# Feed-forward of an attention block: two passes of 768 tokens in halves of 384, against three passes of 512

## The edit

The feed-forward runs three times over spans of 512 tokens instead of twice over 768. The heads are read in another order, so that the tokens of both batches lie side by side in `x_high` and `x_low` and a span can cross from one batch to the other. Up, mid and in products move 512 columns and are done once per chunk; mix has 4 tiles of tokens. All weights are loaded and cut three times. PE now runs in products of chunk f and then mix of chunk f - 2, with four `g` buffers; on DVE the last subtraction of a chunk (`g_low`) comes before the next chunk's clamp. Up sums alternate between banks 0 to 2 and banks 3 to 5 by chunk; before the first chunk of a span PE waits until the four output tiles of the span before are copied out of PSUM.

```diff
+    SPAN = 512
+    SPANS = BATCH * S // SPAN
+    OWN = SPAN // P
+    OWNERS = 4
...
-        ("h_high", [P, UP_CHUNKS, S], F32R),
-        ("h_low", [P, UP_CHUNKS, S], F32R),
-        ("y_high", [P, MID_CHUNKS, S], F32R),
-        ("y_low", [P, MID_CHUNKS, S], F32R),
-        *[(f"g_high{i}", [P, S], F32R) for i in range(3)],
-        *[(f"g_low{i}", [P, S], F32R) for i in range(3)],
-        ("work_a", [P, 2, HALF], F32),
-        ("work_b", [P, 2, HALF], F32),
-        ("work_c", [P, 2, HALF], F32),
-        ("staged", [P, TILES, D_OUT], F32),
+        ("h_high", [P, UP_CHUNKS, SPAN], F32R),
+        ("h_low", [P, UP_CHUNKS, SPAN], F32R),
+        ("y_high", [P, MID_CHUNKS, SPAN], F32R),
+        ("y_low", [P, MID_CHUNKS, SPAN], F32R),
+        *[(f"g_high{i}", [P, SPAN], F32R) for i in range(OWNERS)],
+        *[(f"g_low{i}", [P, SPAN], F32R) for i in range(OWNERS)],
+        ("work_a", [P, 2, SPAN], F32),
+        ("work_b", [P, 2, SPAN], F32),
+        ("work_c", [P, 2, SPAN], F32),
+        ("staged", [P, OWN, D_OUT], F32),
...
-    def side_bank(j):
-        return bank[:, 6 + j, 0:HALF]
-
-    def second_bank(j):
-        return bank[:, 4 + j, 0:HALF]
-
+    def side_bank(n):
+        return bank[:, 6 + n, 0:SPAN]
+
+    x_tokens, x_rest = (x[:, :, :].rearrange("p (d b) s -> p d (b s)", b=BATCH) for x in (x_high, x_low))
+    out_tiles = out.rearrange("b t p o -> (b t) p o")
...
+        def source(h):
+            return DC * BATCH * ((h // 2) % BATCH) + 2 * (h // (2 * BATCH)) + h % 2
...
+        with sp.Fori(1, DC) as d:
             for n in two:
-                prepare(2 * pair + n, n, True)
+                prepare(4 * d + n, n, 2 * d + n, 2 * d + (DC * BATCH - 2 + n))
+            for n in two:
+                prepare(4 * d + (2 + n), n, 2 * d + (DC * BATCH + n), 2 * d + n)
...
-            with sp.Fori(0, FF_CHUNKS - 1, 2) as c:
-                for n in two:
-                    load_ring(w_in, c + n, c + (UP_CHUNKS + MID_CHUNKS + n), n)
-                    sp.wait_ge(x_low_ready, PAIRS + 2)
-                    load_last(c + n, n)
+            first_in = UP_CHUNKS + MID_CHUNKS
+            for n in two:
+                load_ring(w_in, n, first_in + n, n)
+            sp.wait_ge(x_low_ready, PAIRS + 2)
+            load_last(0, 0)
+            with sp.Fori(2, FF_CHUNKS - 1, 2) as c:
+                for n in two:
+                    load_ring(w_in, c + n, c + (first_in + n), n)
+                    load_last(c + (n - 1), 1 - n)
+            load_last(FF_CHUNKS - 1, 1)
...
-        with pool.Fori(0, BATCH) as b:
+        with pool.Fori(0, SPANS) as b:
             def cut_ring(c, at, cols, n):
                 pool.wait_ge(ring_loaded[n], (16 * STREAMED // 2) * b + 8 * (c - n) + (8 * at + 16))
-                pool.wait_ge(chunk_summed[1], STREAMED * b + c + (at + 1))
+                pool.wait_ge(chunk_summed, STREAMED * b + c + (at + 1))
                 pool.wait_ge(ring_low_ready, STREAMED * b + c + (at + 2))
                 gate(2)
                 nc.gpsimd.tensor_scalar(ring_high[n][:, 0:cols], ring_raw[n][:, 0:cols], 1.0, 1.0,
@@ -438,7 +450,7 @@
 
             def cut_last(c, n):
                 pool.wait_ge(last_loaded[n], 8 * FF_CHUNKS * b + 8 * (c - n) + 16)
-                pool.wait_ge(mixed, FF_CHUNKS * b + c + 1)
+                pool.wait_ge(mixed, FF_CHUNKS * b + c + OWNERS)
                 pool.wait_ge(last_low_ready, FF_CHUNKS * b + c + 2)
                 gate(3)
                 nc.gpsimd.tensor_scalar(out_high[n][:, :], out_raw[n][:, :], 1.0, 1.0,
@@ -454,15 +466,14 @@
                 for n in two:
                     cut_ring(c + n, UP_CHUNKS, MID_COLS, n)
             before = UP_CHUNKS + MID_CHUNKS
-            cut_ring(0, before, IN_COLS, 0)
+            for n in two:
+                cut_ring(n, before, IN_COLS, n)
             with pool.Fori(0, FF_CHUNKS - 3, 2) as c:
-                cut_ring(c + 1, before, IN_COLS, 1)
-                cut_last(c, 0)
-                cut_ring(c + 2, before, IN_COLS, 0)
-                cut_last(c + 1, 1)
-            cut_ring(FF_CHUNKS - 1, before, IN_COLS, 1)
-            cut_last(FF_CHUNKS - 2, 0)
-            cut_last(FF_CHUNKS - 1, 1)
+                for n in two:
+                    cut_ring(c + (2 + n), before, IN_COLS, n)
+                    cut_last(c + n, n)
+            for n in two:
+                cut_last(FF_CHUNKS - 2 + n, n)
...
-        with act.Fori(0, BATCH) as b:
-            with act.Fori(0, UP_CHUNKS) as c:
-                for j in two:
-                    act.wait_ge(chunk_summed[j], STREAMED * b + c + 3)
-                    nc.scalar.activation(work_a[:, j, :], bank[:, 3 * j, 0:HALF], ACT.Copy).then_inc(up_copied, 1)
-                    act.wait_ge(sums_free[j], SUMS_USES * b + c + 2)
-                    high_of(h_high[:, bass.ds(c, 1), j * HALF:(j + 1) * HALF].rearrange("p a q -> p (a q)"),
-                            work_c[:, j, :]).then_inc(h_high_ready, 1)
+        with act.Fori(0, SPANS) as b:
+            with act.Fori(0, UP_CHUNKS - 1, 2) as c:
+                for n in two:
+                    act.wait_ge(chunk_summed, STREAMED * b + c + (n + 3))
+                    nc.scalar.activation(work_a[:, n, :], bank[:, 3 * n, 0:SPAN], ACT.Copy).then_inc(up_copied, 1)
+                    act.wait_ge(sums_free, UP_CHUNKS * b + c + (n + 3))
+                    high_of(h_high[:, bass.ds(c + n, 1), :].rearrange("p a q -> p (a q)"),
+                            work_c[:, n, :]).then_inc(h_high_ready, 1)
             with act.Fori(0, MID_CHUNKS - 1, 2) as c:
                 for n in two:
-                    for j in two:
-                        act.wait_ge(chunk_summed[j], STREAMED * b + c + (UP_CHUNKS + n + 3))
-                        high_of(y_high[:, bass.ds(c + n, 1), j * HALF:(j + 1) * HALF].rearrange("p a q -> p (a q)"),
-                                bank[:, 3 * j + n, 0:HALF]).then_inc(y_high_ready, 1)
-            def gate_hidden(c, n, own, summed_in=side_bank):
-
-                unit = 2 * FF_CHUNKS * b + 2 * c + 2 * n
-                for j in two:
-
-                    act.wait_ge(clamped, unit + (j + 1))
-                    nc.scalar.activation(work_b[:, j, :], summed_in(j), ACT.Relu,
-                                         bias=minus_one[:, :]).then_inc(side_free[j], 1)
-                    nc.scalar.activation(work_a[:, j, :], work_a[:, j, :], ACT.Square, bias=one_half[:, :],
+                    act.wait_ge(chunk_summed, STREAMED * b + c + (UP_CHUNKS + n + 3))
+                    high_of(y_high[:, bass.ds(c + n, 1), :].rearrange("p a q -> p (a q)"),
+                            bank[:, 3 * n, 0:SPAN]).then_inc(y_high_ready, 1)
+            with act.Fori(0, FF_CHUNKS - OWNERS + 1, OWNERS) as c:
+                for own in range(OWNERS):
+                    n, unit = own % 2, FF_CHUNKS * b + c + own
+                    act.wait_ge(clamped, unit + 1)
+                    nc.scalar.activation(work_b[:, n, :], side_bank(n), ACT.Relu,
+                                         bias=minus_one[:, :]).then_inc(side_free, 1)
+                    nc.scalar.activation(work_a[:, n, :], work_a[:, n, :], ACT.Square, bias=one_half[:, :],
                                          scale=0.5).then_inc(squared, 1)
-                    if j == 0 and own < 2:
-                        act.wait_ge(mixed, FF_CHUNKS * b + c + (n + 1))
-                    act.wait_ge(g_ready, unit + (j + 1))
-                    high_of(g_high[own][:, j * HALF:(j + 1) * HALF], work_c[:, j, :]).then_inc(g_high_ready, 1)
-
-            gate_hidden(0, 0, 0)
-            gate_hidden(0, 1, 1, second_bank)
-            with act.Fori(2, FF_CHUNKS - 3, 2) as c:
-                for n in two:
-                    gate_hidden(c, n, n)
-            gate_hidden(FF_CHUNKS - 2, 0, 0)
-            gate_hidden(FF_CHUNKS - 2, 1, 2)
-
-            act.wait_ge(out_stored, 16 * TILES * b + 16 * TILES)
-            for t in range(GROUP):
-                act.wait_ge(out_summed, (TILES - 1) * b + (t + 1))
-                nc.scalar.activation(staged[:, t, :], bank[:, t, 0:D_OUT], ACT.Copy).then_inc(sums_free[0], 1)
-            for t in range(TILES):
-
-                act.wait_ge(sums_free[t // GROUP], SUMS_USES * b + (UP_CHUNKS + t % GROUP + 2))
-                act.dma_start(out[bass.ds(b, 1), t].rearrange("a p o -> (a p) o"),
+                    act.wait_ge(mixed, unit + 2)
+                    act.wait_ge(g_ready, unit + 1)
+                    high_of(g_high[own][:, :], work_c[:, n, :]).then_inc(g_high_ready, 1)
+
+            act.wait_ge(out_stored, 16 * OWN * b + 16 * OWN)
+            for t in two:
+                act.wait_ge(out_summed, (OWN - 1) * b + (t + 1))
+                nc.scalar.activation(staged[:, t, :], bank[:, t, 0:D_OUT], ACT.Copy).then_inc(out_copied[0], 1)
+            for t in range(OWN):
+
+                act.wait_ge(out_copied[t // 2], 2 * b + (t % 2 + 2))
```

(246 more changed lines are left out.)

6 lines of the change are left out of this document (1 added, 5 removed).

## The computation

```python
x = attention(q, k, v, proj)                       # (1536, 512): softmax where the hash buckets of q and k agree
h = maximum(maximum(x @ w1, x @ w2), x @ w3)       # "up": 512 -> 768
y = h @ moe_w_out                                  # "mid": 768 -> 512
u = y @ w_in                                       # "in": 512 -> 2048
g = where(u >= 1, u, where(u <= -1, 0, (u + 1) ** 2 / 4))
out = g @ w_out                                    # "mix": 2048 -> 512
```

## The kernel as it stood

| | before |
|---|---|
| median of three runs | 720.2 us (719.46 to 720.52) |
| profiled execution, its own time | 721.19 us |
| its span | 719.4 us |
| PE busy | 700.6 us, 97% |
| PE weight load (PEld) busy | 602.7 us, 84% |
| DVE busy | 402.9 us, 56% |
| ACT busy | 315.3 us, 44% |
| POOL busy | 400.4 us, 56% |
| chain that ended last, share of PE | 83% |
| mean bandwidth | 81 GB/s |

### Profiler output for the unedited kernel

How to read it: one execution, slowest core, us unless ns; L and a number is a source line. 1 busy time by engine, 2 the same in 40 slices (tenths; PEclk the granted TensorE clock), 3 DMA queues, 4 the chain that set the end, 5 groups by cost and what they waited for, 6 DMA issues and landing times.

```text
span 719.4 us, 12506 instructions
## 1 busy us (share of the span) xinstructions
PE 700.6 (97%) x3988; PEld 602.7 (84%) x3988; DVE 402.9 (56%) x728; ACT 315.3 (44%) x614; POOL 400.4 (56%) x457
## 2 busy tenths in 40 slices
PE   6799999999999899999999999999999999999997
PEld 4666666676666599999999999989999999999996
DVE  5788998998988443532354444433452245444443
ACT  5777777787776411111343333431111134334332
POOL 4676877877776823514664554463341465554541
PEclk9899999999999999999999999999999999999999
DMA  7235334433512212011121112324111213112202
GB/s 231 82 96 160 94 92 126 140 92 94 147 51 101 63 47 78 22 44 55 71 89 58 58 58 76 115 74 141 46 28 38 71 53 87 58 58 63 82 15 87
DMA packets 25115, 58.30 MB, mean 81 GB/s; under 512 B 3476, under 2 KB 5524, under 8 KB 25096
## 3 DMA queue, kind: packets, MB, share of 16 engines
q1 hardware_dynamic: 23368, 54.92, 25.3%
q10 hardware_dynamic: 1728, 3.15, 1.2%
HBM read 51.40 MB, written 3.15 MB: 76 GB/s over the span
## 4 chain that ended last, share of the span: by engine, by line
PE 83%; POOL 6%; DVE 6%; issue 3%; DMA 1%; ACT 1%; SPq 0%; POOLq 0%; DVEq 0%
PE bank L912 22%; PE bank L914 22%; PE bank L913 22%; PE bank L851 6%; PE bank L837 5%; POOL weights L390 4%; PE bank L868 3%; PE bank L871 3%; DVE minus_max L701 2%; POOL k_mask L376 1%; DVE pt L667 1%; DVE k_mask L657 1%; PE bank L824 1%; POOL gate_cell L350 0%; DMA both_raw<-k_t 0%
## 5 line engine op out<-in xcount | busy, mean ns | idle before, releaser
L350 POOL TENSOR_TENSOR gate_cell<-identity 1x1 f32<-1x1 f32 x145 | 28.8, 198 | 290.8 <-PE bank L914 236.5
L435 POOL TENSOR_TENSOR ring_low<-ring_raw,ring_high 128x512 fp32r<-128x512 f32 (+2 forms) x52 | 106.9, 2055 | 4.3
L701 DVE TENSOR_REDUCE minus_max<-bank 128x1 f32<-128x768 f32 x96 | 91.7, 955 | 23.7 <-PE bank L871 22.5
L503 ACT ACTIVATE weights<-bank,minus_max 128x768 f32<-128x768 f32 x96 | 86.5, 902 | 41.6 <-DVE minus_max L701 40.3
L912 PE MATMUL bank<-x_high,ring_high 128*128 x288 | 96.3, 334 | 0.0
L914 PE MATMUL bank<-x_high,ring_low 128*128 x288 | 96.2, 334 | 0.0
L913 PE MATMUL bank<-x_low,ring_high 128*128 x288 | 96.2, 334 | 0.0
L390 POOL TENSOR_SCALAR weights<-weights,row_inv,row_uniform 128x768 f32<-128x768 f32 x96 | 92.9, 974 | 0.0
L837 PE MATMUL bank<-identity,weights 128*128 128x128 f32 x576 | 83.7, 280 | 5.5 <-POOL weights L390 2.3
L914 PE MATMUL bank<-y_high,ring_low 128*128 128x384 f32 x256 | 86.2, 337 | 0.0
L913 PE MATMUL bank<-y_low,ring_high 128*128 128x384 f32 x256 | 86.2, 337 | 0.0
(11 more groups left out here) (94 smaller groups left out, 1338.6 us busy)
## 6 DMA issues: line engine op xcount, KB each, us to landing
ring_raw<-w_up SPq DMA_DIRECT2D x12, 768.0 KB, 4.4
ring_raw<-w_in SPq DMA_DIRECT2D x32, 256.0 KB, 2.7
out_raw<-w_out SPq DMA_DIRECT2D x32, 256.0 KB, 2.6
q_raw<-q_t SPq DMA_DIRECT2D x16, 384.0 KB, 4.6
k_raw<-k_t SPq DMA_DIRECT2D x16, 384.0 KB, 5.5
both_raw<-q_t SPq DMA_DIRECT2D x16, 192.0 KB, 3.3
both_raw<-k_t SPq DMA_DIRECT2D x16, 192.0 KB, 3.5
v_raw<-v_r SPq DMA_DIRECT2D x16, 192.0 KB, 2.4
```

Of the source, the lines that this page charges most:

```text
L435: nc.gpsimd.tensor_tensor(ring_low[n][:, 0:cols], ring_raw[n][:, 0:cols], ring_high[n][:, 0:cols].bitcast(F32), ALU.subtract).then_inc(rin ...
L503: nc.scalar.activation(weights[:, i, :].rearrange("p (j k) -> p j k", j=2), bank[:, 2 * (i % 2):2 * (i % 2) + 2, 0:HALF], ACT.Exp, bias=mi ...
L701: nc.vector.tensor_reduce(minus_max[:, s:s + 1], bank[:, 2 * (i % 2):2 * (i % 2) + 2, 0:HALF], AX.XY, ALU.max, negate=True).then_inc(max_r ...
```

## A guess before measuring

The prediction took PE to bound the feed-forward, so only its work and new waits count: 720.2 - 4.7 (wider matmuls) + 4.8 (between spans) + 1.8 (end of up) = 722.1; it predicted 721.9 us, range 717.2 to 728.0.

## Timing with the edit

New time over old: 1.010, so slower.

The change made the kernel slower: 727.77 us (median of 4 runs, 725.83 to 729.07) against 719.88 us (median of 4 runs of the kernel before, 719.46 to 720.52), a ratio of 1.010 with an interval of 1.0088 to 1.0111.

The account below looks back on a forecast made before the run.

Parts of the forecast that it names:

- two new waits: PE waits between spans, 4.8 us over two boundaries, and at the end of the up products, 1.8 us over three.
- each of two boundaries: Between spans, PE waits 2.2 to 2.7 us for the cut of the first up chunk; 4.8 us in all.
- each end of the up products: After the last up sum, h takes about 4.0 us against 3.4 us of matmuls not needing it: 0.6 us, three times.
- the gate's chain: In and mix part: an estimated 4.2 us per chunk plus collisions with POOL, against 5.5 us of PE; should fit.
- the gain of the wider matmuls: Feed-forward: 1920 matmuls of 384 columns, 332.7 us, become 1440 of 512, about 328.0 us; a gain of 4.7 us.
- The rival: First cut of a span hidden, h chain nearly so: 716.5 us; faster by over 0.2% had chance 0.2.

## Looking back

### Why the prediction was right on the direction and short on the size

The forecast was 721.9 us with a range of 717.2 to 728.0 and a chance of 0.52 of slower. The time is 727.8, which is 7.9 us slower, where 1.7 were forecast from the prediction's own 720.2 (its sum, 722.1, has 1.9). The direction came out, and two new waits had the right place and size. That the time still lies in the range, 0.2 us below its end, is luck: no term of the prediction stood for the part that brought it there.

**The main cause of the loss.** Between two spans PE stands still 2.43 and 2.45 us, 4.9 us in all, until GpSimd has cut the first chunk of up weights. Behind six of nine such pauses traced in this kernel and its variants PE also came back at 1.2 GHz, and the up stage behind took 1.6 us longer. That such a pause costs this is shown apart from the change: the kernel before with one pause of 2.8 us put in lost 4.3 us; its trace has 2.84 in the pause and 1.57 in the stage behind it. With the change's pauses broken up into shorter ones (the cut done earlier), no stage ran slow in the trace, the clocks of all four executions were at 0.992 to 0.995, and the kernel took 724.2 us.

**Right: the waits.** The prediction gave 2.2 to 2.7 us for each of two boundaries, from a cut of 5.2 us behind the last `w_out` chunk that keeps its length while the two mixes beside it lose 2.7 us. They took 2.43 and 2.45. Two small errors nearly cancel in this: GpSimd's operation just ahead of that cut, `out_low`, took 1.77 us instead of 1.29, and PE came to its end 0.3 us later because of a short wait before the last mix. The prediction gave 0.6 us for each end of the up products; they took 0.53. The Trainium skill ("SBUF — State Buffer", section "SBUF: two separate sides") says that VectorE and GpSimd exclude each other for a whole instruction where they use the port pair they share. The trace agrees: `out_low`, 1.3 us nearly everywhere, takes 1.77 at the boundary beside VectorE's `g_low`, and `g_low`, 0.69 us alone, lasted 3.15 us beside the early cut.

**Right: the gate's chain fits.** The prediction took the work of VectorE and ScalarE on a chunk of g to fit into PE's 5.5 us. They kept up with 5.54 us per chunk, and PE waited for them in no steady part.

**Missed: the clock.** The sum had a wait cost its own length, and nothing for what comes behind it. No pause of PE stood in the feed-forward before, but the trace before did hold one of this length, in the ramp of the attention: PE stood 2.26 us for a DMA and then ran at the lower level for some 6 us. The first block is a line of the timeline (start, duration, instruction, the wait before it), the second has a row for each 2 us (busy us and count of PE, PEld, DVE, ACT and POOL, then the granted clock, the DMA share and GB/s).

```profile
22.63 0.98 PE L868 MATMUL bank<-k_mask,q_mask 128*128 128x384 f32 x2 [2.26 <-DMA q_mask<-k_mask]
```

```profile
22.00:24.00 2.00, 1.37 (x4) 1.35 (x5) 0.55 (x1) 1.42 (x3) 2.00 (x3) 0.50 0.83 223
24.00:26.00 2.00, 2.00 (x10) 1.96 (x9) 1.40 (x2) 1.17 (x3) 2.00 (x2) 0.50 0.97 338
26.00:28.00 2.00, 2.00 (x9) 1.58 (x7) 1.08 (x2) 1.10 (x3) 0.65 (x1) 0.50 0.42 128
```

Around it PE is also only partly busy, so it prices no spell in the feed-forward, but it is a sign that there can be one. (In the page before, the second of the 40 slices has PE at seven tenths and the granted clock at eight; the feed-forward is where PE is full without a gap.) Over nine pauses of 2.4 to 2.8 us between passes, in five traces, the clock fell behind six and stayed at 2.4 GHz behind three. In the traced execution of the changed kernel it fell behind neither. Its other three executions are 1.5, 3.3 and 2.4 us longer at clocks of 0.990, 0.988 and 0.988. Traces of variants of this kernel had 1.7 us more at 0.990 with one spell and 3.0 us more at 0.988 with two, so one or two spells of 1.6 us fit. They were not traced, so there it is inferred and not shown, and a part of the spread can lie in the first 40 us. The Trainium skill ("TensorE: Matmul & The Clock Gate", section "HAM oscillation — how this bites in real kernels") describes matmuls that start cold again behind a wait. The traces here agree in kind, for single pauses from 2.4 us on.

**Mis-sized: the gain of the wider matmuls.** The step said that 1920 matmuls of 384 columns, 332.7 us, become 1440 of 512 for 328.0, a gain of 4.7. It took the cost of a mix matmul (0.228 us) for all. Up came out a little better, at 226.8 ns. But mid takes 234.2 ns and in 233.8, so that 1440 matmuls take 332.3 us. The old ones take 334.2 us when mid and in are counted with their own 176.6 and 173.9 ns rather than up's 173.3. The gain is 1.9 us. Where the 7 ns come from is open. They don't hang on the place of the operands (moved by 32 bytes: 233.3 ns), hardly on the moving operand (x in place of y: 231.5 ns, and the mix beside it slower by as much), and not on the number of chunks or waits (every product done twice: 234.2 ns). They don't follow the other engines' activity either: in the trace a mid matmul takes 234.3 ns beside a busy GpSimd and 233.8 beside an idle one, and 234.2 and 234.1 beside VectorE. The Trainium skill ("TensorE: Matmul & The Clock Gate", section "Wait — 56ns, not 53.3ns?") has 215.7 ns for 512 columns back to back at the higher clock. No stage of this kernel, which loads weights before each matmul, comes below the 226.8 of up.

**The sum again**, from the traced execution before to the one after: 719.4 - 1.9 (matmuls) + 4.9 (between spans) + 1.6 (end of up) + 0.9 (short waits before the last mix of a span, 0.3 each) - 0.7 (shorter tail) - 0.7 (earlier start, which is not the change's) + 0.5 (small steps not traced to a cause) = 724.0 us. The other executions have spans of 725.5 to 727.3. The prediction's sum had 1.9 us of loss and 7.9 were measured. From the first up product on the traces show 5.3, so 3.4 of the missing 6.0 us are shown, 2.8 of them in the gain of the wider matmuls; the other 2.6 lie in executions that were not traced.

**The rival** of the prediction, that the first cut of a span would be hidden and the time be 716.5 us, did not come about. Even with the cut moved ahead, it held up VectorE's work and GpSimd's last cuts of `w_out`: pauses came up again before the last two mixes, 3.9 us in place of about 5.5 with the short ones there.

### What to carry to other kernels

Before cutting a stage into more passes, look at what hides behind the tail of a pass, and subtract what the tail loses: here 2.7 us less mix at each end turned a cut that was 0.5 us early into one that was 2.4 us late, and more passes pay it more often. Count for each new pause of a busy TensorE its length and, in many executions, a spell at half clock behind it (here 1.6 us behind a pause of 2.4 to 2.8 us), and look at the clocks of all executions, as one trace may show none. Look for such a spell behind any pause of that length in the trace before, wherever it stands. Take the cost of a matmul from the stage it is in: the same 512 columns cost 227 to 234 ns in four stages of one kernel.

### What the chip showed that was not expected

- Pauses of TensorE of 2.4 to 2.8 us, with full work ahead and behind, were followed by a spell at 1.2 GHz in six of nine cases traced; in the trace with the cut of the first up chunk moved ahead, four pauses of 0.3 to 1.8 us were not. A spell took in some 8 matmuls of 0.43 us, or 10 of 0.32 us at 384 columns, and cost 1.6 us either way.
- 512-column matmuls with the same instructions and the same precision ran at 226.8 ns in the up stage, at 227.8 in mix and at 234 in mid and in, steadily, and a change in one stage of the alternating pair in and mix was given back in the other: 5.54, 5.54, 5.54 and 5.55 us for 24 matmuls in four kernels.
